# Three of the first six tile loads of x issued from a second engine's queue

**Profiler page.** One profiled execution on the slowest core, in us unless ns is written; L12 is line 12 of the kernel. 1 busy time (PEld: TensorE's weight loads), 2 busy tenths in 40 slices (PEclk: granted clock), 3 DMA queues, 4 the chain that ended last, 5 costly groups with the idle time before them and its releaser, 6 DMA issues.

```text
span 951.5 us, 14156 instructions
## 1 busy us (share of the span) xinstructions
PE 940.4 (99%) x4541; PEld 769.1 (81%) x4541; DVE 780.3 (82%) x782; ACT 792.1 (83%) x887; POOL 521.7 (55%) x274
## 2 busy tenths in 40 slices
PE   9899999999999999999999999999999999999997
PEld 6568888888888888888888888888888888888886
DVE  5888888888888888888788888888888888888786
ACT  4588888888888888888888888888888888888896
POOL 0566565555565565555555555555555556555565
PEclk9999999999999999999999999999999999999999
DMA  9310101101001001001001001001000000000000
GB/s 332 106 47 10 23 3 21 23 1 23 17 6 22 11 11 22 11 11 22 11 11 22 11 11 22 10 12 22 8 14 19 9 15 14 13 18 5 12 12 16
DMA packets 74443, 24.03 MB, mean 25 GB/s; under 512 B 58272, under 2 KB 69680, under 8 KB 74160
## 3 DMA queue, kind: packets, MB, share of 16 engines
q1 hardware_dynamic: 73920, 23.61, 9.8%
q10 hardware_dynamic: 496, 0.07, 0.0%
HBM read 10.61 MB, written 6.39 MB: 18 GB/s over the span
## 4 chain that ended last, share of the span: by engine, by line
PE 95%; DVE 1%; ACT 1%; DMA 1%; issue 1%; SPq 1%; POOL 0%; DVEq 0%
PE y_ps L418 18%; PE y_ps L423 18%; PE y_ps L419 18%; PE u_ps L418 9%; PE u_ps L423 9%; PE u_ps L419 9%; PE t_ps L609 9%; PE y_ps L630 1%; DMA x_nat<-in_x 1%; PE u_ps L437 1%; PE u_ps L449 1%; PE t_ps L437 1%; SPq L376 0%; PE u_ps L540 0%; DMA hw<-hw_halves 0%
## 5 line engine op out<-in xcount | busy, mean ns | idle before, releaser
L1155 POOL TENSOR_TENSOR gate_lo<-gate,gate_hi 128x1024 fp32r<-128x1024 f32 (+1 forms) x199 | 468.7, 2355 | 383.4 <-ACT gate_hi L796 383.4
L1041 DVE SCALAR_TENSOR_TENSOR gate<-u_ps,angle 128x1024 f32<-128x1024 f32 (+1 forms) x196 | 237.3, 1211 | 83.0 <-ACT angle L770 82.8
L776 ACT ACTIVATE turns<-u_ps 128x1024 int32<-128x1024 f32 (+1 forms) x197 | 200.0, 1015 | 123.5 <-PE u_ps L423 122.3
L999 DVE SCALAR_TENSOR_TENSOR angle<-turns,u_ps 128x1024 f32<-128x1024 int32 (+1 forms) x197 | 236.4, 1200 | 63.0 <-ACT turns L776 60.0
L1016 DVE SCALAR_TENSOR_TENSOR relu_lo<-t_ps,relu_hi 128x1024 fp32r<-128x1024 f32 (+1 forms) x195 | 231.9, 1189 | 0.9 <-ACT relu_hi L782 0.9
L796 ACT ACTIVATE gate_hi<-gate 128x1024 fp32r<-128x1024 f32 (+1 forms) x199 | 207.0, 1040 | 1.4 <-DVE gate L1041 1.3
L770 ACT ACTIVATE angle<-angle 128x1024 f32<-128x1024 f32 (+1 forms) x200 | 207.5, 1037 | 0.6 <-DVE angle L999 0.4
L782 ACT ACTIVATE relu_hi<-t_ps 128x1024 fp32r<-128x1024 f32 (+1 forms) x195 | 195.0, 1000 | 3.3 <-PE t_ps L609 3.3
L418 PE MATMUL y_ps<-relu_hi,wo_both 128*128 128x512 f32 (+1 forms) x402 | 154.6, 386 | 0.0
L419 PE MATMUL y_ps<-relu_hi,wo_both 128*128 128x512 f32 (+1 forms) x402 | 154.0, 384 | 0.0
L418 PE MATMUL y_ps<-gate_hi,wo_both 128*128 128x512 f32 (+1 forms) x398 | 153.3, 386 | 0.3 <-ACT gate_hi L796 0.3
(11 more groups left out here) (152 smaller groups left out, 759.2 us busy)
## 6 DMA issues: line engine op xcount, KB each, us to landing
out<-out_stage SPq DMA_DIRECT2D x96, 64.0 KB, 2.2
a_t<-a_turned SPq DMA_DIRECT2D x352, 16.0 KB, 1.8
x_nat<-in_x SPq DMA_DIRECT2D x9, 512.0 KB, 9.2
wi<-in_moe_w_in SPq DMA_DIRECT2D x2, 1024.0 KB, 14.7
x_nat<-in_x SPq DMA_DIRECT2D x6, 256.0 KB, 4.5
hw<-hw_halves SPq DMA_DIRECT2D x12, 64.0 KB, 2.0
a_t<-a_turned SPq DMA_DIRECT2D x12, 8.0 KB, 1.8
x_nat<-in_x SPq DMA_DIRECT2D x1, 96.0 KB, 10.9
```

The source lines that it names most:

```text
L776: act.activation(turns[:, c.ring, :, 0:c.width()], u_banks(c), ACT.Identity, bias=0.25).then_inc(turns_set, 1)
L999: dve.scalar_tensor_tensor(out=angle[:, c.ring, :, 0:wide], in0=turns[:, c.ring, :, 0:wide], scalar=0.25, in1=u_banks(c), op0=ALU.subtract ...
L1041: dve.scalar_tensor_tensor(out=gate_of(e), in0=u_banks(e), scalar=TWO_PI, in1=angle[:, e.ring, :, 0:e.width()], op0=ALU.mult, op1=ALU.mult ...
L1155: pool.tensor_tensor(lo[:, 0:n], gate_of(g)[:, 0:n], hi[:, 0:n], ALU.subtract).then_inc(gate_lo_set, 1)
```

**Timings so far.**

| what | before |
|---|---|
| median of 3 runs | 952.64 us (952.52 to 953.06) |
| the profiled execution | 953.23 us, span 951.5 us |
| TensorE busy | 940.4 us, 99% of the span |
| VectorE, ScalarE, GpSimd busy | 780.3, 792.1, 521.7 us |
| x tile loads (256 KB), median issue to landing | 4.5 us |
| x pair loads (512 KB), median issue to landing | 9.2 us |
| granted TensorE clock | 0.999 |

**Task.**

```python
def _attn_ref(x, inducing):            # x (1, 12480, 128), inducing (32, 128)
    def mab(q, kv):
        s = scale * (q @ kv.transpose(0, 2, 1))
        s = s - s.max(-1, keepdims=True)
        a = np.exp(s)
        a /= a.sum(-1, keepdims=True) + 1e-09
        return a @ kv
    h = mab(I, x)
    return mab(x, h)
...
    h = x @ w_in;   g = np.maximum(h, 0.0) + alpha * np.minimum(h, 0.0);  x = g @ w_out    # d_ff 2048
    h = x @ w_in2;  g = h * np.cos(h);                                    out = g @ w_out2 # d_ff 2048
```

**Patch.** The loads of the tiles 1, 3 and 5 (counted from 0) move from SyncE's queue to ScalarE's, behind the two small loads there. The tiles, their sizes, their semaphores and everything that waits on them are as before.

```diff
         @block.sync
         def _(sp):
-            for t in range(ALONE):
+            for t in range(0, ALONE, 2):
                 sp.dma_start(x_nat[:, t * J:(t + 1) * J, :].rearrange("p j c -> p (j c)"), x_tok[:, t, :]
                              ).then_inc(x_in[t], 16)
             for t in range(ALONE, NF, 2):
...
             act.dma_start(ind[:], inducing).then_inc(ind_in, 16)
             act.dma_start(alpha_rows[:], alpha.rearrange("(b p) -> b p", b=FB)).then_inc(alpha_in, 16)
+            for t in range(1, ALONE, 2):
+                act.dma_start(x_nat[:, t * J:(t + 1) * J, :].rearrange("p j c -> p (j c)"), x_tok[:, t, :]
+                              ).then_inc(x_in[t], 16)
```

**After the run.** About level: a run takes 0.39% more time than it did.

The kernel after takes 956.07 us (median of 8, 955.16 to 957.84) against 952.75 us (951.88 to 953.13) of the kernel before in the same rounds: 3.3 us slower, a ratio of 1.0039 with a 95% interval of 1.0029 to 1.0048. The profiled executions have spans of 954.2 and 951.5 us. Two executions far outside all others, one of 1349.79 us of the kernel before and one of 1922.55 us of an experiment, are left out everywhere. Everything that differs lies in the first 38 us.

What follows compares the result with a forecast made beforehand. Loads were taken to bound TensorE's transposes in the first ten microseconds; 0.1 to 0.4 us off 952.64, of which contention may take back some, gave 952.4 us, range 951.6 to 953.5.

Steps and rivals of the forecast that it cites:

- TensorE's waits in this stretch: First ten microseconds, transposes of x: loads bound TensorE, which idled 0.48 us before the fifth tile.
- that 0.30 of 1.5 us: From 1.5 to 3 us the DMA engines were busy for 0.70; earlier requests could fill the rest, 0.45 us of transfer.
- the sum's order of the tiles: Loads of the first six tiles: sooner issue takes 0.1 to 0.4 us off 952.64, the early pair competing with the sixth tile.
- the price of contention: Early loads of x: two queues share busy engines and the pair competes with the sixth tile, taking back some gain.
- The other side: Early pair takes bandwidth from the sixth tile, up to 1.4 us late; kernel 954.0 us; slower by over 0.2%: 0.06.
- ScalarE's table load is free: Start of ScalarE: its 1.28 us table load moves back about 1.3 us, ending near 4.3, before its first copy at 5.6.
- Nothing later in the kernel changes: After the first ten microseconds, where the change acts: no change claimed.

**Why the prediction was wrong.**

The prediction was 952.4 us, within 951.6 to 953.5, with 0.89 on no change beyond 0.2%. Measured were 956.07 us, 0.39% slower.

**The main cause.** Three of the first six tiles of x moved to ScalarE's queue and landed late, because the loads that SyncE's queue could now issue sooner went ahead of them. In the kernel after, the first packet of the second tile moved only 2.14 us after the first tile's; from 4 to 9 us the two queues then moved 0.70 and 0.82 MB, about half each; the second tile landed at 8.04 us, where before TensorE had found it ready when the first was done, at about 5.5 us. The fourth and the sixth tile came near 10.1 and 11.5 us. TensorE takes the tiles in order, so it idled 1.83 and 0.64 us, its granted clock was at 1.2 GHz from about 9.5 to 13 us, and the first scores started 3.6 us late. The number that shows it: with ScalarE's queue unchanged and only SyncE's third and fifth tile and its pairs issued 0.9 us later, the kernel took 953.44 us instead of 956.07, with ratios of 1.0014 (1.0004 to 1.0023) and 1.0039 (1.0029 to 1.0048) to the kernel before; the second tile's first packet came after 1.23 us, and the three tiles took 5.0 to 6.5 us to land instead of 6.3 to 8.8. With the two small loads taken from ahead of ScalarE's tiles as well, it took 952.39 us, or 953.23 us where those tiles were issued 0.7 us later, ratios of 1.0002 and 1.0000. So two queues by themselves cost nothing here, and gained nothing.

This agrees with the Trainium skill, "DMA: Bandwidth & Descriptors", section "Queues, rings and completion order": SyncE's and ScalarE's queues each have a ring on every one of the same 16 DMA engines, and an engine with work in several takes turns between them. The 0.70 and 0.82 MB fit such turns; a second queue brought no second set of engines.

**Point by point.**

- That TensorE's waits in this stretch are for loads was right: before it waited 0.48 us for the fifth tile, after 1.83 and 0.64 us for the second and the fourth.
- "Earlier requests can fill only that 0.30 of 1.5 us" promised up to 0.45 us of transfer. Nothing of it came: the DMA engines' share from 1.5 to 3 us stayed at 0.70, with 210 GB/s against 215.
- The step that failed is the sum's order of the tiles, and with it the price of contention, put at no more than a part of a gain of 0.1 to 0.4 us, or 1.4 us at worst, where the measured loss was 3.3. The sum treated the six as if they would land in their order whichever queue they were in, with the pair competing only with the sixth. The first pair did compete (holding all pairs back until the second tile had landed brought 956.07 down to 954.53 us), but with all three tiles on ScalarE's queue, and SyncE's own third and fifth tile (landed at about 4.2 and 6.6 us) came before them. The first victim was the second tile, which TensorE needs first: it came some 2.5 us too late for TensorE (8.04 against about 5.5), where the prediction had only the sixth late, by 1.4. SyncE's tiles did land sooner, after 2.9 us in the median, and waited unused for the second.
- The other side was forecast in direction but at 954.0 us, with too few tiles late. It also left out the clock. With matmuls whose results nothing uses put into the waits, the clock stayed at 2.4 GHz and the kernel took 954.74 us, 1.3 less than without them. How much of the 3.3 us the lowered clock takes is not settled by this: the two intervals touch (1.0012 to 1.0032, 1.0029 to 1.0048), two of the eight executions of the kernel after had a mean granted clock of 1.000 and took 957.10 and 957.29 us, and after a wait of 1.11 us, in the kernel that only delayed SyncE's later loads by 0.9 us, the clock stayed at its upper level.
- That ScalarE's table load is free was right: it ran from 3.19 to 4.47 us, ahead of ScalarE's first copy at 6.24.
- "Nothing later in the kernel changes" was right for the work, not for its alignment: 3.5 us behind at the last copy of x became 2.7 in the span. Most of that is a gap of 0.62 us in TensorE's work before 31.98 us, which the profile of the kernel before has and no other profile shows; its cause is open.

What stays open: why ScalarE's first tile does not start sooner while SyncE's early line runs. Issued at 1.49, 1.74 or 2.25 us, with or without small loads ahead, its first packet came 1.86 to 2.33 us after the first tile's; with SyncE's line 0.9 us later, after 0.65 to 1.23. And the small loads' own share is open: taking away them alone, with ScalarE's issue 0.5 us later, gave 954.90 us, but its interval (1.0011 to 1.0031) touches that of the kernel after (1.0029 to 1.0048). With the small loads requested by GpSimd instead, the second tile landed at 5.1 us although SyncE's line was early, but the kernel took 955.11 us, as the inducing points came late and TensorE stood idle for 1.15 us.

**What to carry to other kernels.**

Where the DMA engines are already full, spreading loads over a second queue does not bring more, but takes away their order: two queues share the engines, and what one queue gains by a shorter line is a later load that overtakes an earlier one in the other. Keep loads that are consumed in order in one queue, which was the fastest arrangement here or level with it, or give the less urgent line a little delay: 0.9 us was enough to win back about two thirds or more of the loss. Holding it until an urgent load has landed is too long: that gave back about half and left the DMA engines at a share of 0.04 to 0.06 for part of the time from 7.5 to 9 us. A late first load may cost more than its wait: in the kernel after, TensorE came back from the second of its waits at half its clock, which a wait of 1.11 us in another kernel did not bring.

**What the runs showed of the hardware that was not expected.**

- The same loads landed quite differently from one execution to another: the second tile at 8.04 us in the kernel after and at about 6.7 us where idle TensorE was given matmuls to do, although the loads are the same. That is more than several of the differences between the kernels measured here, so causes here are judged by medians and by the start of transfers, and landings of a single profile with care.
- TensorE ran at half speed where the granted clock says 1.00: the first tile's four transposes at 5.09 us in the kernel after took 1.11 us, and in the kernel before eight of the same kind took 1.09 from 4.89. With the small loads on SyncE's queue and ScalarE's tiles issued later, eight took 1.91 us from 5.08, with no wait before them and 1.00 in the column. So at the start of the program the column does not show every stretch of half speed, and its end differs from one execution to another.
- The 16 KB load of the inducing points took 2.4 us to land from ScalarE's queue in the kernel before. Requested by GpSimd it took 2.9 us when that was GpSimd's first work (issued at 1.32 us), and 4.4 when it was issued at 1.51.
- A VectorE operation that takes 0.24 us took 0.52 to 1.01 us in six of nine profiles, and each time ended 0.03 to 0.04 us after the GpSimd instruction that was running when it began (32.16 after 32.12 us in the kernel before).
